# Two state products of a chunked recurrence as one product in 64-column tiles, with Y finished in its own chunk and one expert's weights split later

### What is the reference?

```python
# 1. recurrence over 768 steps, for 4 x 8 heads of 48 dimensions
k_n = k / (np.linalg.norm(k, axis=-1, keepdims=True) + 1e-06)
for t in range(S):
    y[:, :, t] = np.einsum('bhd,bhde->bhe', q[:, :, t], state)
    v_old = np.einsum('bhde,bhd->bhe', state, kt)
    state = state + bt[:, :, :, None] * np.einsum('bhd,bhe->bhde', kt, vt - v_old)
# 2. top-1 mixture of 8 experts, 3072 tokens of 384, hidden 1024
expert_idx = np.argmax(x @ w_gate, axis=1)
out[mask] = gate_w[mask, None] * (np.maximum(xe @ w1[e], 0.0) @ w2[e])
# 3. a dense layer, hidden 2048
h = x @ w_in
return (h * (1.0 / (1.0 + np.exp(-h)))) @ w_out
```

### Which lines change?

K S and Q S have the same right-hand side. `of_state` now loads K and Q of a head together as a 64-column weight tile and makes both in one product, into two shared banks (`kqs_bank`). Half of the heads have K and Q swapped in memory, and each product fills 64 partitions: K S and Q S of a head lie side by side. P U is added onto Q S in place, and Y is taken out in the chunk's own turn; the next `of_state` waits for that. The residual and Y's copy work on both banks, 768 elements instead of 384. The gram is made in two halves around the update of S and the output. Y's rows go to DRAM in runs of 96 numbers instead of 48.

The weights of expert 7 (4 of 32 pieces) are no longer split in the recurrence. Two are split before slot 0, one in slot 0 and one in slot 1, and stored then. A threshold of -1 gives each expert at least one slot, so that expert 7 is not used before slot 7. The pieces of the dense layer's weights start two slots later, and the gate's three operations move behind the tokens' numbers.

```diff
+    EA = 7
-    NP = 4 * E
+    NP = 4 * EA
+    NL = 4 * (E - EA)
+    LB = 3
...
-            X_sb = sba("X_sb", [P, G, D])
+            X_sb = sba("X_sb", [P, 2, G, D])
-            Y_sb = sba("Y_sb", [P, 2, G, D])
+            Y_sb = sba("Y_sb", [P, 2, 2, G, D])
...
-            cut.append(cut[-1] + (2 if c >= NC - IB or c in range(IB, NC - IB, IB) else 1))
+            cut.append(cut[-1] + (2 if c >= NC - IB else 1))
...
+        LATE_FIRST, LATE = 2, NL - 2
+        late_in = lambda j: range(LATE_FIRST + j, min(LATE_FIRST + j + 1, NL))
+        k_first = lambda j: j % 2 == 0
+        half = lambda j: slice(j // 2 * 64, j // 2 * 64 + 64)
+        k_of = lambda j: slice(0, C) if k_first(j) else slice(C, 2 * C)
+        state_out = lambda t: t[:, :, 0:G * D]
...
             def of_state(c):
                 if c:
                     pe.wait_ge(s_copied, c)
+                    pe.wait_ge(y_out, c)
...
-                        m = pe.matmul(ks_bank[rows(j), cols(u)], KQ[turned(j), c % NQ, j // 2, u, 0:C], S_sb[turned(j), c % 2, j // 2, u],
-                                      start=True, stop=True, tile_position=(j % 2 * 64, j * C))
-                m.then_inc(ks_mm, 1)
+                        m = pe.matmul(kqs_bank[half(j), j % 2, cols(u)], KQ[turned(j), c % NQ, j // 2, u], S_sb[turned(j), c % 2, j // 2, u],
+                                      start=u == 0, stop=True, tile_position=(j % 2 * 64, j // 2 * 64), skip_group_check=True)
+                m.then_inc(kqs_mm, 1)
...
             def outputs(c):
                 pe.wait_ge(u_copied, c + 1)
                 pe.wait_ge(p_masked, c + 1)
-                if c:
-                    pe.wait_ge(y_out, c)
                 for u in range(G):
                     for j in range(HQ):
-                        pe.matmul(y_bank[rows(j), cols(u)], KQ[turned(j), c % NQ, j // 2, u, C:], S_sb[turned(j), c % 2, j // 2, u],
-                                  start=u == 0, stop=False, tile_position=(j % 2 * 64, j * C), skip_group_check=True)
-                for u in range(G):
-                    for j in range(HQ):
-                        m = pe.matmul(y_bank[rows(j), cols(u)], P_sb[rows(j), c % NQ, u], U_sb[rows(j), u], start=False, stop=u == G - 1,
-                                      tile_position=(j * C, j * C), skip_group_check=True)
+                        m = pe.matmul(kqs_bank[rows(j ^ 1), j % 2, cols(u)], P_sb[rows(j), c % NQ, u], U_sb[rows(j), u], start=False, stop=u == G - 1,
+                                      tile_position=(j * C, (j ^ 1) * C), skip_group_check=True)
                 m.then_inc(y_mm, 1)
...
                 of_state(c)
-                if c:
-                    outputs(c - 1)
-                solve(c)
-                if ahead:
-                    gram(c + LEAD)
-                if c + 1 < NC:
-                    add_to_state(c)
                 if c >= 3:
                     logits(c - 3)
                 if c >= 2:
                     turn_rows(c - 2)
-            outputs(NC - 1)
+                solve(c)
+                if ahead:
+                    gram(c + LEAD, slice(0, G // 2))
+                if c + 1 < NC:
+                    add_to_state(c)
+                outputs(c)
+                if ahead:
+                    gram(c + LEAD, slice(G // 2, G))
...
-                act.copy(Y_sb[:, c % 2].rearrange("p u d -> p (u d)"), y_bank[:, 0:G * D]).then_inc(y_out, 1)
+                act.copy(Y_sb[:, c % 2].rearrange("p w u d -> p w (u d)"), state_out(kqs_bank)).then_inc(y_out, 1)
...
                 copy_u(c)
-                for i in todo[0:1] if len(todo) == 2 else []:
+                for i in todo[0:1]:
                     convert(i, 1)
-                if c:
-                    take_y(c - 1)
                 if c % IB == 0 and n < NI:
                     norm_sqrt(n)
                 if c + 1 < NC:
                     copy_s(c)
-                if c:
-                    store_y(c - 1)
-                for i in todo[-1:]:
-                    convert(i, len(todo) % 2)
-                for i in todo[1:2]:
-                    convert(i, 1)
+                take_y(c)
+                store_y(c)
                 if c >= 2:
                     copy_rows(c - 2)
+                for i in todo[1:2]:
+                    convert(i, 0)
+                    convert(i, 1)
...
+            def load_late(i):
+                if i >= LB:
+                    act.wait_ge(late_lo, i - LB + 1)
+                e_, layer, begin = w_piece(NP + i)
+                act.dma_start(l_stage[:, i % LB], (w1, w2)[layer][e_, :, begin:begin + PC]).then_inc(late_load[i % LB], 16)
+
+            def split_late(i):
+                act.wait_ge(late_load[i % LB], 16 * (i // LB + 1))
+                if i >= LB:
+                    act.wait_ge(late_store[i % LB], 16 * (i // LB))
+                act.mul(l_parts[:, i % LB, 0], l_stage[:, i % LB], SW).then_inc(late_hi, 1)
...
-            load_piece(0)
+            for i in range(LB):
+                load_late(i)
             act.wait_ge(rt_dve, 4)
             act.activation(expd[:], shifted[:], ACT.Exp).then_inc(exp_done, 1)
+            for i in range(LATE_FIRST):
+                split_late(i)
+            for i in range(LATE_FIRST):
+                store_late(i)
             cast_x(0)
...
-                dve.tensor_tensor(X_sb[:].rearrange("p u d -> p (u d)"), nV[:, c % 2].rearrange("p u d -> p (u d)"),
-                                  ks_bank[:, 0:G * D], ALU.subtract).then_inc(x_done, 1)
+                dve.tensor_tensor(X_sb[:].rearrange("p w u d -> p w (u d)"),
+                                  nV[:, c % 2].rearrange("p u d -> p (u d)").unsqueeze(1).to_broadcast([P, 2, G * D]),
+                                  state_out(kqs_bank), ALU.subtract).then_inc(x_done, 1)
```

More of the change, by code:

```diff
@@ L59, in build @@
         sb = lambda name, shape, dt=F32: ctx.enter_context(nc.sbuf_tensor(name, shape, dt))
-        bank = [ctx.enter_context(nc.psum_tensor(f"bank{i}", [P, 512], F32)) for i in range(6)]
-        s_bank = ctx.enter_context(nc.psum_tensor("s_bank", [P, 2, 512], F32))
-        bank += [s_bank[:, 0], s_bank[:, 1]]
+        psum = lambda name, shape: ctx.enter_context(nc.psum_tensor(name, shape, F32))
+        gram_bank = [psum("bank0", [P, 512]), psum("bank1", [P, 512])]
+        kqs_bank = psum("kqs_bank", [P, 2, 512])
+        u_bank, turn_bank = psum("bank4", [P, 512]), psum("bank5", [P, 512])
+        s_bank = psum("s_bank", [P, 2, 512])
+        bank = [*gram_bank, kqs_bank[:, 0], kqs_bank[:, 1], u_bank, turn_bank, s_bank[:, 0], s_bank[:, 1]]
         gate = sb("gate", [P, NT])
@@ L141, in build @@
             f_stage = sbm("f_stage", [P, PW])
+            l_stage = sbm("l_stage", [P, LB, PC])
+            l_parts = sbm("l_parts", [P, LB, 2, PC], F16)
         xg = sb("xg", [P, 2, BT, DM])
@@ L168, in build @@
         nv_ready = sem("nv_ready")
-        ks_mm, x_done = sem("ks_mm"), sem("x_done")
+        kqs_mm, x_done = sem("kqs_mm"), sem("x_done")
         u_mm, u_copied = sem("u_mm"), sem("u_copied")
@@ L183, in build @@
         halved = sem("halved")
+        thr_made = sem("thr_made")
         l_copied, slots_ready = sem("l_copied"), sem("slots_ready")
+        gate_step = sem("gate_step")
         gate_ready, pos_ready, token_ready = sem("gate_ready"), sem("pos_ready"), sem("token_ready")
@@ L191, in build @@
         f_hi, f_lo = sem("f_hi"), sem("f_lo")
+        late_load, late_store = sems("late_load", LB), sems("late_store", LB)
+        late_hi, late_lo = sem("late_hi"), sem("late_lo")
         xg_first = sems("xg_first", BT)
@@ L210, in build @@
         all_parts = lambda b: 16 * NS * len(range(b, NP, NST))
+        LATE_FIRST, LATE = 2, NL - 2
+        late_in = lambda j: range(LATE_FIRST + j, min(LATE_FIRST + j + 1, NL))
+        late_of = lambda j, b: len(range(b, 4 * max(min(j, E - 1) + 1 - EA, 0), LB))
         rows = lambda j: slice(j * C, j * C + C)
@@ L216, in build @@
         cols = lambda u: slice(u * D, (u + 1) * D)
-        gram_bank, ks_bank, u_bank, y_bank = bank[0:2], bank[2], bank[3], bank[4]
-        turn_bank = bank[5]
+        k_first = lambda j: j % 2 == 0
+        half = lambda j: slice(j // 2 * 64, j // 2 * 64 + 64)
+        k_of = lambda j: slice(0, C) if k_first(j) else slice(C, 2 * C)
+        state_out = lambda t: t[:, :, 0:G * D]
         kq_rows = kq.rearrange("c r d m -> r d c m")
-        x_v = x_dram.rearrange("(s b) m -> s (b m)", b=B).rearrange("s (g j d) -> j s g d", j=HQ, d=D)
+        x_v = x_dram.rearrange("(s b) (j e) -> j s b e", b=B, j=HQ)
         w16_v = w16_dram.rearrange("(e p) h s m -> e h p s m", p=P)
@@ L314, in load_weights @@
             def load_weights(j, layer):
+                for b in range(LB if layer == 0 else 0):
+                    if late_of(j, b):
+                        sp.wait_ge(late_store[b], 16 * late_of(j, b))
                 if j >= NW:
@@ L352, in _, with gram @@
         def _(pe):
```

(126 more changed lines are left out.)

### Where does the old version spend its time?

The page is one execution under the profiler, slowest core; times in us unless marked ns, Lnnn a source line. Parts: engine busy times, 40 slices in busy tenths (PEclk is TensorE's granted clock), DMA queues, the critical chain, the costliest instruction groups (busy, mean ns, idle before and its releaser), DMA issues.

```text
span 1070.9 us, 33266 instructions
## 1 busy us (share of the span) xinstructions
PE 911.5 (85%) x14555; PEld 650.3 (61%) x14555; DVE 490.3 (46%) x1022; ACT 319.6 (30%) x560; POOL 62.4 (6%) x78
## 2 busy tenths in 40 slices
PE   4277778777777639999999999699999999999998
PEld 4176667666666628777777788344645546465564
DVE  3997777777774161222222222366243351623400
ACT  1213232233333212322332222355243241513300
POOL 1000000000000011101110100410000100000000
PEclk9976555566566559999999999899999999999999
DMA  9858878686759655878886570310010100000000
GB/s 211 207 160 228 250 204 250 179 251 179 224 169 282 197 185 192 318 288 289 315 310 202 207 251 24 96 30 1 19 41 8 52 1 23 8 16 15 8 23 30
DMA packets 121808, 159.17 MB, mean 149 GB/s; under 512 B 36976, under 2 KB 96368, under 8 KB 121280
## 3 DMA queue, kind: packets, MB, share of 16 engines
q1 hardware_dynamic: 86560, 129.12, 38.5%
q10 hardware_dynamic: 31584, 17.11, 5.9%
q0 software_dynamic: 3520, 10.82, 3.6%
HBM read 163.49 MB, written 40.70 MB: 191 GB/s over the span
## 4 chain that ended last, share of the span: by engine, by line
PE 71%; DVE 9%; DMA 8%; issue 7%; SPq 3%; ACT 2%; ACTq 0%; POOL 0%; DVEq 0%
PE bank L537 18%; PE s_bank L552 12%; PE s_bank L506 10%; PE bank L495 7%; PE bank L552 6%; DMA W<-w_parts 4%; PE bank L373 3%; PE bank L361 2%; PE s_bank L395 2%; PE bank L429 2%; PE bank L406 2%; PE bank L410 2%; PE bank L384 2%; DVE prod L799 2%; DVE T_inst L802 2%
## 5 line engine op out<-in xcount | busy, mean ns | idle before, releaser
L537 PE MATMUL bank<-xT,WI 128*128 128x512 f16 x864 | 189.8, 381 | 1.1 <-DVE xT L1006 1.1
L537 PEld LDWEIGHTS bank<-xT,WI 128*128 128x128 f16 x864 | 83.7, 98 | 104.7 <-DVE g L1015 4.6
L506 PE MATMUL s_bank<-W,hT 128*128 128x384 f16 x744 | 126.0, 326 | 10.3 <-DVE hT L989 8.6
L495 PE MATMUL bank<-xsT,W 128*128 128x128 f16 x2232 | 131.3, 220 | 2.6 <-issue 2.2
L495 PEld LDWEIGHTS bank<-xsT,W 128*128 128x128 f16 x2232 | 128.5, 99 | 3.8 <-issue 2.6
L552 PE MATMUL s_bank<-WO,gT 128*128 128x384 f16 x768 | 126.9, 326 | 0.0
L506 PEld LDWEIGHTS s_bank<-W,hT 128*128 128x128 f16 x744 | 71.1, 98 | 56.2 <-issue 8.9
L552 PEld LDWEIGHTS s_bank<-WO,gT 128*128 128x128 f16 x768 | 75.1, 98 | 49.0
L1017 DVE TENSOR_TENSOR gT<-g,gT 128x512 f16<-128x512 f32 x96 | 66.4, 692 | 65.7 <-ACT gT L717 65.7
L717 ACT CAST gT<-g 128x512 f16<-128x512 f32 x96 | 59.3, 618 | 83.2 <-DVE g L1015 83.2
L1015 DVE TENSOR_TENSOR g<-bank,sig 128x512 f32<-128x512 f32 x96 | 65.6, 683 | 32.6 <-ACT sig L713 32.6
(11 more groups left out here) (134 smaller groups left out, 869.2 us busy)
## 6 DMA issues: line engine op xcount, KB each, us to landing
W<-w_parts SPq DMA_DIRECT2D x248, 384.0 KB
stage<-in_w SPq DMA_DIRECT2D x128, 192.0 KB, 3.8
w_parts<-parts SPq DMA_DIRECT2D x128, 192.0 KB, 3.5
KQ<-in_kq SPq DMA_DIRECT2D x48, 192.0 KB, 5.6
KV<-in_kv SPq DMA_DIRECT2D x24, 384.0 KB, 6.0
y_sorted<-ys ACTq DMA_DIRECT2D x31, 192.0 KB, 4.4
x_rows<-Y_sb ACTq DMA_DIRECT2D x96, 48.0 KB, 3.6
x_homes<-x_rows SPq DMA_DIRECT2D x24, 192.0 KB, 4.5
```

The costliest lines, as they stand in the source:

```text
L495: m = pe.matmul(b[:, f_ * P:(f_ + 1) * P], w1h(j % NW, pw)[:, kd, fi * P:(fi + 1) * P], xsT[:, j % 2, px, kd * P:(kd + 1) * P], start=(kd ...
L506: m = pe.matmul(b[:, 0:DM], hT[:, j % 2, ph, fi * P:(fi + 1) * P], w2h(j % NW, pw)[:, fi, :], start=(fi == 0 and t == 0), stop=(fi == KF - ...
L537: m = pe.matmul(bank[2 + t % 3][:], wi(pw)[:, kd, fi * P:(fi + 1) * P], xT[:, n % 2, px, kd], start=(kd == 0 and i == 0), stop=(kd == KD - ...
```

### How fast was the old version?

| what | before |
|---|---|
| median of three executions | 1077.78 us |
| the profiled execution's own time | 1072.64 us |
| its span | 1070.9 us |
| recurrence | from about 60 to 364 us of the span |
| one chunk of it near 200 us (start of K S to the next start) | 12.84 and 12.14 us |
| routing, from the last logits to the tokens' numbers | 377.6 to 394.2 us |
| slots | 398 to about 660 us |
| granted TensorE clock, 150:200 / 200:250 / 440:660 us | 0.50 / 0.67 / 1.00 |
| mean DMA share, 150:200 / 200:250 / 440:660 us | 0.80 / 0.82 / 0.69 |
| busy in the span: PE / VectorE / ScalarE | 85% / 46% / 30% |

### Did it help?

The kernel now needs 3.7% more time.

The changed kernel took 1116.15 us (median of 4, 1108.71 to 1117.6) against 1077.26 us for the kernel before beside it: ratio 1.0372, 95% interval 1.0329 to 1.0415. It is slower by 3.7%, where 1054 us was forecast. The profiled execution has a span of 1115.2 us, 44.3 us longer than before.

A forecast was written before the change was run, and what follows sets the result against it. The prediction took TensorE to bound the recurrence, and VectorE its heavy chunks. From 1077.8 us it took 34, 10 and 1 us saved and added 10, 8 and 3 us lost, giving 1054 us, range 1034 to 1071.

The forecast's parts named there:

- TensorE sets the pace: In the recurrence, TensorE was taken to set the time, over about 16 chunks of 12.4 us from 100 to 300 us.
- on other engines for almost nothing: In the recurrence, 100 to 300 us, TensorE was said to wait this little, but to stand 33.7 us in "issue".
- The sum: Whole kernel: 1077.8 - 34 - 10 + 10 + 8 + 3 - 1 = 1054 us.
- The strongest way to the other side: Recurrence: wider weight tiles cancel the saving, Y's copy wait fully exposed, each chunk 0.5 us longer, 1090 us; slower by over 1%: 0.06.
- Dropping 64 products a chunk: TensorE in the recurrence: one group fewer saves 1.4 us a chunk with gaps shared, 34 us in 24 chunks.
- The stalls under "issue": TensorE in the recurrence, read as waiting for its own instructions: a fifth fewer saves 0.4 us a chunk, 10 us.
- the residual and Y's copy: VectorE's wider residual and Y's copy out of the shared banks: 0.4 us a chunk exposed, 10 us lost.
- VectorE's heavy chunks: Recurrence: with slack of 2.1 us a chunk unevenly spread, VectorE, not TensorE, sets the time there; 8 us lost.
- The late pieces: Around slots 0 and 1: four conversions of about 2 us each on ScalarE and on VectorE, 3 us allowed.
- The 1 us saved in routing: In routing, before the slots: a saving of 1 us, set against the 3 us for late weight pieces.

### Why was the prediction wrong?

**The main cause.** The changed kernel is 3.7% slower because its router logits and transposes of finished rows stand ahead of the solve, in TensorE's own order, while SyncE's queue issues the load of those rows only behind the stores and loads of weights of the chunk before. TensorE stood 81.9 us for these loads. With the logits and transposes alone moved back to the end of the chunk, the kernel took 1047.09 us instead of 1116.15 us; with them alone moved ahead of the solve in the kernel before, that one took 1126.52 us instead of 1071.59 us; and with TensorE's order kept and only the load issued one chunk earlier, ahead of those stores, the changed kernel took 1054.48 us. The 1116.15 us come from a round in which the kernel before took 1077.26 us, 5.7 us more than in the other one.

**The step that failed.** The prediction opened with "TensorE sets the pace" and waits "on other engines for almost nothing", and from there it added and took away the work itself. The sum has no term for a group that only changes places, though the diff moves the logits and the transposes ahead of the solve. In the kernel before, logits and transposes came last in a chunk, after the outputs, the solve, a gram and the update of S. The rows had about 9 us more to arrive there (the groups of the chunk near 215 us that lie between K S and the logits took from 214.22 to 222.82 us), and the wait for them was 9.9 us, four times, 4.9 us of it for the last rows, behind the recurrence. It was small because of where it stood, not because the load was quick. Ahead of the solve the load stands in the loop from chunk to chunk. From the residual V - K S at 205.63 us VectorE works through its steps of inversion and its conversions until 217.76 us, SyncE then issues stores and loads of weights for 4.0 us, the rows' load lands 4.7 us after its own issue, and then come the transposes and the solve. VectorE's side job, which only had to be done in time before, now stood on the critical path. The recurrence became a chain over TensorE, VectorE, SyncE's queue and the DMA, and the way to the first step of routing grew by 38.6 us.

**The strongest way to the other side was named wrongly too.** It was that 64-column weight tiles cost as much more as the dropped group saved, and that the copy of Y is fully exposed, for 1090 us. The 64-column product took 25.1 ns apiece in the changed kernel against 24.6 ns before. In the two faster kernels it took more, 29.1 ns with the transposes at the end and 28.3 ns with the load issued earlier; at 29.1 ns the 64 products of a chunk cost about 0.3 us more, 7 us in 24 chunks (an estimate from these rows), where the dropped group cost 1.6 us a chunk. The wait for Y's copy was 10.3 us over the recurrence of the changed kernel, the 10 us that the sum had for it and for the wider residual. With the transposes at the end it was instead the residual that showed, 27.8 us.

**What was right, and by luck.** Without the move the total came out. With the transposes back at the end, the kernel gained 24.5 us on the kernel before it (1071.59 to 1047.09 us, interval 18 to 31 us) where the sum gave 24 (1077.8 to 1054). Its terms did not, so the agreement is in part luck. Dropping 64 products a chunk was to save 34 us; TensorE's busy time in the recurrence fell by 25.7 us in the changed kernel and by 19.7 us in the one with transposes at the end (228.83 to 209.11 us), some of it given back to the wider tiles. The stalls under "issue" were to shrink by 10 us, a fifth (the 64 of a chunk's 393 products are a sixth); TensorE's rows of that kind between 60 and 420 us sum to 65.2 us in the kernel before and 17.9 us in the one with transposes at the end. These two kernels have different instruction counts, but the kernel before with only the transposes moved had the same 33,266 instructions and 30.2 us. So the stall is not a fixed price per instruction: where TensorE waits for something else, less of it shows. Why it arises stays open. Against that, the residual and Y's copy were put at 10 us and VectorE's heavy chunks at 8 us, and TensorE waited 27.8 us for the residual, 1.2 us in each chunk. Near 208 us 1.03 us of that is the residual itself; in the kernel before, the output of the chunk before lay between K S and the solve and hid it.

**Late weights and routing.** The late pieces were priced at 3 us for their conversions in the slots. Those are not on the chain. With the transposes at the end, the kernel with late pieces needed 4.5 us more behind the start of routing than one that splits all pieces in the recurrence, 4.0 us of it in the second gather of tokens (7.05 instead of 3.04 us). Against that it reached routing 10.2 us earlier, a gain that the sum did not have. Both amounts are from one execution of each; the medians of four, 1047.09 and 1048.82 us, are not to be told apart. The 1 us saved in routing did not come (16.86 to 16.71 us): in the kernel before, the gate's 0.6 us on VectorE hid two products of TensorE that now stand on the chain.

### What carries over to other kernels?

When a diff moves a group of instructions within an engine's order, price the move like an added operation: look up what the group waits for, when the producer of that is issued, and what now stands behind it. A small wait in the profile holds only for the place where it was measured. A queue that issues DMA in order passes on every wait of the entries ahead: put loads that a critical engine needs ahead of stores that wait for a side job's conversions, or the side job gets onto the critical path.

### What did the runs show of the hardware that was not expected?

- A queue's time to issue counts: four stores and four loads of 192 KB each took SyncE 2.01 and 1.99 us, about 0.5 us apiece. Together they delayed the next load by 4.0 us, nearly as long as the 4.7 us that this load then took.
- A float32 product with a 64-column by 48-row weight tile took 25.1, 28.3 and 29.1 ns apiece in three kernels, against 24.6 ns with a 32-column tile (100 to 300 us, granted clock 0.63, 0.64, 0.57 and 0.58): between 2 and 18% more for twice the columns. Why the three differ was not tested.
- TensorE's stalls under "issue" fell from 65.2 us to between 17.9 and 30.2 us in all five other kernels, which wait more elsewhere, also in the one with the same number of instructions.
- A gather of 128 rows took 7.05 us instead of 3.04 us when 768 KB stores and a load of late pieces, and their conversions on VectorE, ran beside it; which of them slowed it was not tested.
